# Experts stage: the low parts of x (slots 0 to 2) and h (slots 0 and 1) move from GpSimd to VectorE, read from PSUM

### Which function is being tuned?

```python
def reference(**kwargs):
    ...
    attn_out = _attn_ref(**attn_kwargs)
    B, H, S, D = attn_out.shape                      # 4, 8, 576, 64
    x = np.ascontiguousarray(attn_out.transpose(0, 2, 1, 3)).reshape(B * S, H * D)
    x = _moe_ref(x=x, **moe_kwargs)
    return _moe2_ref(x=x, **moe2_kwargs)

def _moe2_ref(x, w_gate, w_output_gate, w1, w2):     # x 2304 x 512, w1 8 x 512 x 1024, w2 8 x 1024 x 512
    logits = x @ w_gate
    e_idx = np.argmax(logits, axis=1)
    ...
    for e in range(E):
        mask = e_idx == e
        h = np.maximum(x[mask] @ w1[e], 0.0)
        ye = h @ w2[e]
        out[mask] = gate_w[mask, None] * eom[mask, e, None] * ye
    return out.astype(np.float32)
```

### What does the change do?

For slots 0 to 2 of x and slots 0 and 1 of h, DVE makes the rest. It subtracts the rounded copy in SBUF from the turned block in PSUM, and ACT leaves out the plain copy for these. PE waits for DVE before it writes that PSUM tile again. The DVE subtractions stand at fixed places between its weight pieces: x of slot 0 after piece 3 of expert 0, x of slot 1 and h of slot 0 after piece 7 of expert 0, x of slot 2 after piece 3 of expert 1, h of slot 1 after piece 6 of expert 1. All other slots stay with POOL.

```diff
--- before.py
+++ after.py
@@ -1033,6 +1033,7 @@
     HC = FE // 512
     BLK = NT // P
     PIECES = KD + KF // 2
+    DVE_SLOTS = 2
     ident = sh["ident"]
     base = sh["base"]
     wH, w_raw = sh["wH"], sh["w_raw"]
@@ -1188,18 +1189,18 @@
 
             gather(0)
             gather(1)
-            low_x(0)
             token_weight(0)
             for j in range(SLOTS + 1):
                 if j + 2 < SLOTS:
                     gather(j + 2)
-                if j >= 1:
+                if j >= 1 + DVE_SLOTS:
                     for c in range(HC):
                         low_h(j - 1, c)
                 if j >= 2:
                     scatter(j - 2)
                 if j + 1 < SLOTS:
-                    low_x(j + 1)
+                    if j >= DVE_SLOTS:
+                        low_x(j + 1)
                     token_weight(j + 1)
             scatter(SLOTS - 1)
             for par in range(2):
@@ -1219,6 +1220,8 @@
                 pe.wait_ge(gathered[j % 2], 16 * (j // 2 + 1))
                 if j >= 1:
                     pe.wait_ge(x_high, j)
+                if 1 <= j <= DVE_SLOTS + 1:
+                    pe.wait_ge(x_ready, j)
                 for k in range(KD):
                     mm = pe.transpose(ptx[:, k * P:(k + 1) * P], xg[j % 2][:, k * P:(k + 1) * P], ident[:, :])
                 mm.then_inc(x_turned, 1)
@@ -1227,6 +1230,8 @@
                 pe.wait_ge(h_ready, HC * j + c + 1)
                 if j >= 1:
                     pe.wait_ge(h_high, HC * (j - 1) + c + 1)
+                if 1 <= j <= DVE_SLOTS:
+                    pe.wait_ge(hT_ready, HC * (j - 1) + c + 1)
                 for k in range(4):
                     mm = pe.transpose(pth[c][:, k * P:(k + 1) * P], h_sb[c][:, k * P:(k + 1) * P], ident[:, :])
                 mm.then_inc(h_turned, 1)
@@ -1286,7 +1291,8 @@
                 if j >= 1:
                     act.wait_ge(x_ready, j)
                     act.wait_ge(first_done, j)
-                act.activation(xT[:, :, :], ptx[:, :], ACT.Copy)
+                if j > DVE_SLOTS:
+                    act.activation(xT[:, :, :], ptx[:, :], ACT.Copy)
                 act.activation(xH[:, :, :], ptx[:, :], ACT.Copy).then_inc(x_high, 1)
 
             def router(j):
@@ -1307,7 +1313,8 @@
                 if j >= 1:
                     act.wait_ge(hT_ready, HC * (j - 1) + c + 1)
                     act.wait_ge(second_done, j)
-                act.activation(hT[c][:, :, :], pth[c][:, :], ACT.Copy)
+                if j >= DVE_SLOTS:
+                    act.activation(hT[c][:, :, :], pth[c][:, :], ACT.Copy)
                 act.activation(hH[:, 4 * c:4 * c + 4, :], pth[c][:, :], ACT.Copy).then_inc(h_high, 1)
 
             def scale_out(j):
@@ -1404,13 +1411,34 @@
                 dve.tensor_tensor(wL[:, e % 2, i, :], w_raw[:, i, :], wH[:, e % 2, i, :].bitcast(F32), ALU.subtract
                                   ).then_inc(w_ready, 1)
 
-            for i in range(PIECES):
+            def low_x(j):
+                dve.wait_ge(x_high, j + 1)
+                dve.tensor_tensor(xL[:, :, :], ptx[:, :].rearrange("p (k c) -> p k c", c=P), xH[:, :, :].bitcast(F32),
+                                  ALU.subtract).then_inc(x_ready, 1)
+
+            def low_h(j):
+                for c in range(HC):
+                    dve.wait_ge(h_high, HC * j + c + 1)
+                    part = slice(4 * c, 4 * c + 4)
+                    dve.tensor_tensor(hL[:, part, :], pth[c][:, :].rearrange("p (k c) -> p k c", c=P),
+                                      hH[:, part, :].bitcast(F32), ALU.subtract).then_inc(hT_ready, 1)
+
+            for i in range(KD):
                 low_part(0, i)
+            low_x(0)
+            for i in range(KD, PIECES):
+                low_part(0, i)
+            low_x(1)
+            low_h(0)
             high_part(1, 0)
             for m in range(PIECES, NE * PIECES):
                 if m + 1 < NE * PIECES:
                     high_part((m + 1) // PIECES, (m + 1) % PIECES)
                 low_part(m // PIECES, m % PIECES)
+                if m == PIECES + KD - 1:
+                    low_x(2)
+                if m == 2 * PIECES - 2:
+                    low_h(1)
 
 
 def expert_pieces(sh, w1, w2, e):
```

### What did one profiled run look like?

One profiled execution on the slowest core, in us unless ns is written; L12 is line 12 of the kernel. 1 busy time (PEld: TensorE's weight loads), 2 busy tenths in 40 slices (PEclk: granted clock), 3 DMA queues, 4 the chain that ended last, 5 costly groups with the idle time before them and its releaser, 6 DMA issues. The chain is left out here.

```text
span 1229.3 us, 19114 instructions
## 1 busy us (share of the span) xinstructions
PE 1106.5 (90%) x6132; PEld 924.4 (75%) x6132; DVE 570.4 (46%) x1233; ACT 425.7 (35%) x878; POOL 520.9 (42%) x571
## 2 busy tenths in 40 slices
PE   1888888989869999999999999999159999999996
PEld 1777777878758888888888888887148888888885
DVE  2687878777743333333333333333350426681410
ACT  2565666656432111111112112111133434343432
POOL 4688889887410000000100000000165768986752
PEclk9899999998989999999999999999569999999998
DMA  6778899886430010000000000003271335662100
GB/s 141 184 205 224 203 230 235 220 216 177 96 125 9 19 34 18 17 17 17 17 17 17 17 17 17 26 9 112 85 253 36 129 104 184 216 198 93 62 25 0
DMA packets 66956, 123.68 MB, mean 101 GB/s; under 512 B 9946, under 2 KB 21506, under 8 KB 66886
## 3 DMA queue, kind: packets, MB, share of 16 engines
q1 hardware_dynamic: 62278, 111.27, 32.1%
q0 software_dynamic: 4608, 11.51, 3.1%
HBM read 70.60 MB, written 16.23 MB: 71 GB/s over the span
## 5 line engine op out<-in xcount | busy, mean ns | idle before, releaser
L740 POOL DMA_INDIRECT idlist<-ids,pos x18 | 18.9, 1050 | 449.0 <-DVE pos L980 449.0
L925 DVE TENSOR_TENSOR gs<-pg,sig 128x512 f32<-128x512 f32 x54 | 37.3, 691 | 243.1 <-ACT sig L863 243.1
L367 PE MATMUL heads_out<-v_hl,pTH 128*128 128x208 f32 x480 | 125.8, 294 | 0.0
L369 PE MATMUL heads_out<-v_hl,pTL 128*128 128x208 f32 x480 | 119.8, 282 | 0.0
L1397 DVE CAST wH<-w_raw 128x1024 fp32r<-128x1024 f32 x56 | 49.0, 877 | 148.7 <-PE ph L1247 104.9
L863 ACT ACTIVATE sig<-pg 128x512 f32<-128x512 f32 x54 | 32.3, 598 | 247.1 <-PE pv L777 247.1
L346 PE MATMUL turned<-ident,probs 128*128 128x128 f32 (+1 forms) x480 | 76.6, 269 | 27.7 <-DVE pTL L492 26.5
L369 PEld LDWEIGHTS heads_out<-v_hl,pTL 128*128 128x128 f32 x480 | 95.7, 199 | 0.0
L1404 DVE TENSOR_TENSOR wL<-w_raw,wH 128x1024 fp32r<-128x1024 f32 x64 | 92.8, 1459 | 6.2 <-ACT wH L1325 6.2
L367 PEld LDWEIGHTS heads_out<-v_hl,pTH 128*128 128x128 f32 x480 | 95.6, 199 | 0.0
L1245 PE MATMUL ph<-wH,cxH 128*128 x200 | 82.4, 412 | 12.6 <-POOL cxL L1170 12.6
(11 more groups left out here) (187 smaller groups left out, 2878.5 us busy)
## 6 DMA issues: line engine op xcount, KB each, us to landing
w_raw<-w SPq DMA_DIRECT2D x64, 512.0 KB, 4.3
kH_st<-kH SPq DMA_DIRECT2D x64, 144.0 KB, 2.8
kL_st<-kL SPq DMA_DIRECT2D x64, 144.0 KB, 3.0
gv_raw<-gv_chunks SPq DMA_DIRECT2D x12, 512.0 KB, 5.6
v_raw<-v_pairs SPq DMA_DIRECT2D x16, 320.0 KB, 4.0
y_mid<-yr SPq DMA_DIRECT2D x18, 264.0 KB, 2.1
q_raw<-q_pairs SPq DMA_DIRECT2D x16, 288.0 KB, 3.7
k_raw<-k_pairs SPq DMA_DIRECT2D x16, 288.0 KB, 5.0
```

The source lines that it names most:

```text
L367: pe.matmul(out[:, 0:WIDE], pTH[g % 2][:, part], values, start=False, stop=False, skip_group_check=True)
L369: last = pe.matmul(out[:, 0:WIDE], pTL[g % 2][:, part], values, start=False, stop=(j == i), skip_group_check=True)
```

### What were the times without the change?

| | |
|---|---|
| median of 3 runs | 1230.4 us (1229.49 to 1233.67) |
| the profiled execution | 1231.23 us, span 1229.3 us |
| PE busy over the span | 1106.5 us (90%) |
| DVE busy | 570.4 us (46%) |
| ACT busy | 425.7 us (35%) |
| POOL busy | 520.9 us (42%) |

### Did it help?

New time over old: 0.9911, so faster.

| | before | after |
|---|---|---|
| median of 7 runs of each | 1232.35 us (1228.88 to 1233.67) | 1220.46 us (1216.11 to 1226.03) |
| ratio, 95% interval | | 0.9911 [0.9883, 0.9938] |
| profiled execution, span | 1231.23 us, 1229.3 us | 1217.09 us, 1215.1 us |

The kernel after is faster, clear of the spread of the runs, by just under 1%. The ratio is worth 11.0 us, with an interval of 7.6 to 14.4 us (0.0089, 0.0062 and 0.0117 of 1232.35). The two profiled executions differ by 14.2 us of span.

What follows compares the result with a forecast made beforehand. It took PE to wait for the rests of x at the start of the experts stage and be busy throughout later. 10.3 us (slot 0's 1.2 included) plus 2.7 us of clock made 13.0 us, for 1217.6 us, range 1214.5 to 1223.5.

Steps and rivals of the forecast that it cites:

- Slot 0 starts 1.2 us earlier: Start of experts stage: xT copy goes, DVE subtracts in 0.69 instead of 1.26 us, PE starts near 893.4, about 1.2 us earlier.
- Slot 1's first product starts 10.3 us earlier, slot 0's part included: Slot 1: xL follows near 904.0, PE starts near 904.2 instead of 914.5, 10.3 us less, the 1.2 us included.
- The clock gives 2.7 us more: Slot 1's 24 matmuls: without the wait at 2.4 instead of 1.2 GHz, 5.6 instead of 8.3 us, 2.7 us less.
- DVE's pieces of expert 1 come about 6 us later, and that costs nothing: DVE's weight pieces of expert 1: about 6 us later, but PE needs them only at slot 5, near 948; nothing lost.
- The rests that DVE now makes for later slots come in time; if not, PE waits anew in slots 2 and 3 at half clock, for 1238 us: Slot 2's x ready near 914.4, wanted 916.8; slot 1's h 921 against 923. Strongest way to slower: 1238 us; slower 0.03.
- 0 to 6 us may be given back by POOL's small operations and gathers: POOL's token operations and slot 3 gather under DVE work, slot 2's gather 13 us less to land: 0 to 6 us back.
- The sum, 13.0 us, and 1217.6 us in all: Whole kernel: slot 1's earlier start plus the clock gain, 13.0 us; 1217.6 us predicted, faster with 0.94.

### Why was the prediction right?

The main cause: before, DVE made the weight pieces of expert 1 back to back (8 casts and 7 of the 8 subtractions, from 900.24 to 913.09 us), and POOL's subtraction for the rest of x of slot 1, which arrived in the middle of them, was not done until they were. It took 9.16 us where the same shape takes 1.25 to 1.3 us elsewhere, PE waited 9.82 us for it, and then ran the first product of slot 1 at half clock. With DVE merely waiting in three places, and POOL still doing every subtraction, that subtraction took 1.25 us and the kernel took 1222.02 us against 1232.64 us, 0.9922 [0.9894, 0.9950]; the full change has 0.9911 [0.9883, 0.9938].

Point by point:

- **Slot 0 starts 1.2 us earlier.** It was 1.11 us (2.75 instead of 3.86 us from the first turn of x): ACT's plain copy of 0.6 us goes, and DVE subtracts in 0.69 us where POOL took 1.26 us. DVE's price was taken from another subtraction of the same size out of PSUM, 0.691 us, and held.
- **Slot 1's first product starts 10.3 us earlier, slot 0's part included.** It was 10.63 us (23.71 to 13.08 us from the first turn of x). Before, slot 1 started 23.7 us from there in each execution, since it waited for POOL, and POOL for the end of DVE's pieces. Now its start follows slot 0's first product, which takes 7.1 to 8.2 us by the moment at which the clock rises, and took 7.73 us here. The forecast had carried the 8.23 us of before on into the sum; the 0.50 us between them is luck of that execution, and two smaller steps took 0.2 us of it back, which leaves the 0.3 us.
- **The clock gives 2.7 us more.** It was 2.71 us in the two profiles (8.51 to 5.80 us); the granted clock was 0.50 after the long wait before, and 1.00 after. The size is not firm: in a second execution of the kernel before the product took 7.37 us, and with the stream moved 8.01 us, because the clock rose earlier, so that this part is 1.6 to 2.7 us, and that it met the forecast so closely is luck. Nor is it priced alone: with PE's wait filled with matmuls up to its last 1.85 us the clock still fell inside the product, which took 7.37 us. By the Trainium skill ("TensorE: Matmul & The Clock Gate", section "What's actually happening") the lower clock is the default and activity releases it; the trace agrees, 0.50 after 9.82 us of waiting and 1.00 when the wait was 0.80 us.
- **DVE's pieces of expert 1 come about 6 us later, and that costs nothing.** The stream ended 5.5 us later from the first turn of x (27.8 instead of 22.3 us). From slot 1's relu to slot 2's it is 12.27 us in both, and from there to the end 294.0 and 293.95 us, where a second execution of the kernel before took 292.4. PE first needs expert 1 in slot 5, whose first product started at 952.17 us and not near 948 as was forecast; the stream was over at 917.77, so the error is harmless.
- **The rests that DVE now makes for later slots come in time; if not, PE waits anew in slots 2 and 3 at half clock, for 1238 us.** They came in time, and PE had no new wait: the rest of x for slot 2 was ready at 912.56 us and PE started on it at 915.40, that of h for slot 1 was ready at 918.96 and its product started at 921.30. That is 2.8 and 2.3 us to spare, where 2.4 and 2 were forecast.
- **0 to 6 us may be given back by POOL's small operations and gathers.** Nothing was that the profile shows. One small operation of POOL (128x1) did stand for 5.40 us behind DVE's pieces, but nothing on PE's path waited for it. So the allowance was caution that no row needed.
- **The sum, 13.0 us, and 1217.6 us in all.** From the first turn of x to slot 2's relu the two profiles differ by 13.3 us (44.49 and 31.15), and with the second execution of the kernel before by 12.2 us (43.35). The medians of 7 runs differ by 11.9 us and the ratio says 7.6 to 14.4 us. The forecast of 1217.6 us lies 2.9 us below the measured 1220.46 us. It was built on a before of 1230.4 us, and single executions of the new kernel are spread over 9.9 us (1216.11 to 1226.03). In seven profiles the first turn of x, ahead of every edit, lies 7.6 us apart, and the stretch behind slot 2's relu took 292.4 to 299.0 us, so what lies ahead of the change and behind it has a share in that spread; its cause was not looked for.

What the argument did not see is how little of the change was needed. With only the one subtraction of x in slot 1 moved, the stretch was 1.47 us longer than with the full change; with none moved, and DVE pausing in three places, it was 2.20 us longer. So of the 12.2 to 13.3 us the order in which two engines work is worth 10 to 11, and the copies left out and the subtractions out of PSUM, which are the body of the change, are worth the last 2. These are differences of single executions; the medians, 1220.46 us against 1224.18 and 1222.02 us, do not separate the three kernels.

The lock itself is what the Trainium skill describes ("SBUF — State Buffer", section "Who interferes with whom"): VectorE and GpSimd share a pair of ports, a VectorE `tensor_tensor` with both inputs in SBUF or a cast in a two-port mode contends with a GpSimd operation that reads SBUF, and the second to issue blocks until the first is done. Three things in the traces agree. POOL stood still while DVE worked from SBUF; DVE stood still while POOL worked (with only x of slot 1 moved, a DVE subtraction took 4.07 instead of 1.21 us beside POOL's gather and two rests of h, though its record begins 0.45 us before that of the rests, so that it isn't shown who came first); and beside DVE's subtractions out of PSUM, POOL's small operations took their usual 0.2 us (in the kernel after, below, the lines at 902.73, 902.85 and 903.02), while the one at 912.42, amid the weight pieces and of the same shape as that at 903.02, ended 0.13 us after DVE had come to the next subtraction out of PSUM, at 917.69.

```profile
902.73 0.21 POOL L1183 TENSOR_SCALAR esum<-esum 128x1 f32<-128x1 f32 x1
...
903.02 0.19 POOL L1185 TENSOR_TENSOR wden<-esum,eo 128x1 f32<-128x1 f32 x1
...
912.42 5.40 POOL L1185 TENSOR_TENSOR wden<-esum,eo 128x1 f32<-128x1 f32 x1
...
902.85 1.29 DVE L1423 TENSOR_TENSOR hL<-pth,hH 128x512 fp32r<-128x512 f32 x2
...
917.69 1.27 DVE L1423 TENSOR_TENSOR hL<-pth,hH 128x512 fp32r<-128x512 f32 x2
```

What stays open is who wins between two pieces; here the measurement goes beyond a block that ends with the first instruction. In four executions (the kernel before twice, with PE's wait filled, and with DVE's stream moved) POOL waited out four or five casts and as many subtractions in a row, and not just the one instruction that was running when it came. With only x of slot 1 moved, and with the pauses, POOL got in during a stream of the same instructions after 1.1 us or less. It was shut out when it came from idle 3.7 to 4.8 us after the stream's first cast, and let in when it came from idle 2.95 us after it, or 8.3 us after it (1.61 us in all, behind the DVE subtraction that had itself been held up), and at 5.1 us when it came straight from its own gather. That is too little to make a rule of, and no run here tests one.

### What carries over to other kernels?

Look for an operation on GpSimd that is much longer than its fellows of the same shape. Here one of 9.16 instead of 1.25 us was waiting inside the instruction: the profile puts it down as busy, and PE's wait is then laid on GpSimd. Look at what VectorE does in the same microseconds before blaming the engine. Then try the cheapest cure first, waits that keep VectorE's prefetch work out of the way of the operation that the critical path needs (three here, not tested one by one). Moving that operation to VectorE added a little more here, 0.7 us, and moving the rests of the later slots too added some 0.4 us.

A wait of PE costs more than its length where the clock falls in it (here up to 2.7 us on top of 9.8 us), so price the removal of a long wait with both.

### What was not expected of the hardware?

- The shut-out outlasts one instruction: POOL's subtraction of 1.25 us took 9.16, 9.85, 10.28 and 9.86 us in four executions, until DVE's back-to-back pieces were over (it ended 1.1 us behind the last), and yet in the same kind of stream a POOL subtraction got in after about 1.1 us in another kernel (2.36 us in all).
- The clock can fall after PE has started again: with 1.85 us of waiting behind a row of matmuls, the matmuls began about 0.24 us apart for 1 us, as at full clock, and only then the spacing went to 0.43 us for 3.4 us, at a granted clock of 0.50. With 1.91 us of waiting in the kernel with the pauses it did not fall at all (5.79 us for the product).
